# Experts' up products with copied weights as the stationary side, and no transposes of the hidden tile

### What is the reference?

```python
x = attention(q, k, v, a_re, a_im)          # 3072 tokens x 384
x = softplus(x @ w_in) @ w_out              # dense layer, d_ff = 2048
# experts: E = 8, D = 384, F = 1024
logits = x @ w_gate + modality_bias[modality_id]
e_idx = np.argmax(logits, axis=1)
gate_w = softmax(logits)[np.arange(N), e_idx]
for e in range(E):
    mask = e_idx == e
    h = np.maximum(x[mask] @ w1[e], 0.0)
    out[mask] = gate_w[mask, None] * (h @ w2[e])
```

### Which lines change?

Each step's up weights are copied from the ring to a tile of its own (`step_w1`, two of them in turn), the first half by ScalarE, the second by VectorE. Blocks of 128 x 128 of the copy are the stationary side of the up products and `xgT` is the moving one, so that `p1` holds the hidden tile with its features on the partitions; the ReLU writes it to `hidT`, of which there are two. The transposes of the hidden tile and VectorE's copies of them are gone. To make room, `at_row` lies in the second of the new tiles and `cmp` in an output tile.

```diff
-        at_row = sb("at_row", [P, NT, P])
+        step_w1 = [sb(f"step_w1_{i}", [P, KD, FE]) for i in range(2)]
+        at_row = step_w1[1][:, :, :].rearrange("p k (n r) -> p (k n) r", r=P)
...
-        hid = sb("hid", [P, FE])
-        hidT = sb("hidT", [P, FE])
+        hidT = [sb(f"hidT{i}", [P, FE]) for i in range(2)]
...
+        def put_w1(eng, copy, i, s, x):
+
+            place = eng.value_load(which_i[0:1, bass.ds(i, 1)], min_val=0, max_val=RING - 1)
+            need = eng.value_load(loads_i[0:1, bass.ds(i, 1)], min_val=1, max_val=NE)
+            eng.wait_ge(loaded, need)
+            wait(eng, up_done, i * 2 + x - 3)
+            half = slice(x * 512, (x + 1) * 512)
+            copy(step_w1[s][:, :, half], ring1[:, bass.ds(place, 1), :, half].rearrange("p o k f -> p (o k) f")
+                 ).then_inc(w1_put[x], 1)
...
-            def relus(i):
+            def copy(out, in_):
+                return act.activation(out, in_, ACT.Copy)
+
+            def relus(i, s, more=True):
                 for x in range(2):
                     act.wait_ge(up_done, i * 2 + x + 1)
                     if x == 0:
-                        wait(act, h_turned, i * 2)
-                    act.activation(hid[:, x * 512:(x + 1) * 512], p1[x][:, :], ACT.Relu).then_inc(relu_done, 1)
+                        wait(act, step_done, i)
+                    act.activation(hidT[s][:, x * 512:(x + 1) * 512], p1[x][:, :], ACT.Relu).then_inc(relu_done, 1)
+                    if x == 0 and more:
+                        put_w1(act, copy, i + 2, s, 0)
+
+            act.wait_ge(plan_ready, 1)
+            put_w1(act, copy, 0, 0, 0)
+            act.wait_ge(placed, 1)
+            put_w1(act, copy, 1, 1, 0)
...
             def up(i, s, x):
...
+                pe.wait_ge(w1_put[x], i + 1)
                 wait(pe, relu_done, i * 2 + x - 1)
-                for kk in range(KD):
-                    mm = pe.matmul(p1[x][:, :], xgT[s][:, kk * P:(kk + 1) * P],
-                                   ring1[:, bass.ds(place, 1), kk, x * 512:(x + 1) * 512].rearrange("p o f -> p (o f)"),
-                                   start=(kk == 0), stop=(kk == KD - 1))
+                for y in range(4):
+                    f0 = (x * 4 + y) * P
+                    for kk in range(KD):
+                        mm = pe.matmul(p1[x][:, y * P:(y + 1) * P], step_w1[s][:, kk, f0:f0 + P],
+                                       xgT[s][:, kk * P:(kk + 1) * P], start=(kk == 0), stop=(kk == KD - 1))
                 mm.then_inc(up_done, 1)
...
             def step(i, s, k):
 
                 up(i + 1, 1 - s, 0)
-                turn_h(i)
                 up(i + 1, 1 - s, 1)
                 turn_x(i + 2, s, k)
                 down(i, s)
...
             def step(i, s, k):
-                take_h(i, s)
                 take_x(i + 2, s)
+                put_w1(dve, nc.vector.tensor_copy, i + 2, s, 1)
                 if not isinstance(i, int) or i + 4 < STEPS:
                     point(i + 4, s)
                 keep(i + 1, 1 - s, k)
```

More of the change, by code:

```diff
@@ L1380, in route_and_experts @@
         steps = sb("steps", [P, 32])
-        cmp = sb("cmp", [P, 32 * NE])
         tiles = sb("tiles", [P, NE])
@@ L1405, in route_and_experts @@
         xgT = [sb(f"xgT{i}", [P, DM]) for i in range(2)]
-        hid = sb("hid", [P, FE])
-        hidT = sb("hidT", [P, FE])
+        hidT = [sb(f"hidT{i}", [P, FE]) for i in range(2)]
         o_sb = [sb(f"o_sb{i}", [P, DM]) for i in range(2)]
+        cmp = o_sb[1]
         px = ps("px", [P, 512])
@@ L1411, in route_and_experts @@
         p1 = [ps(f"p1_{i}", [P, 512]) for i in range(2)]
-        pht = [ps(f"pht{i}", [P, 512]) for i in range(2)]
         po = [ps(f"po{i}", [P, 512]) for i in range(2)]
@@ L1434, in route_and_experts @@
         relu_done = sem("relu_done")
-        h_turned = sem("h_turned")
-        h_taken = sem("h_taken")
+        w1_put = [sem(f"w1_put{x}") for x in range(2)]
         step_done = sem("step_done")
@@ L1534, in relus @@
                     if x == 0:
-                        wait(act, h_turned, i * 2)
-                    act.activation(hid[:, x * 512:(x + 1) * 512], p1[x][:, :], ACT.Relu).then_inc(relu_done, 1)
-            relus(0)
-            with act.Fori(1, STEPS) as i:
-                relus(i)
+                        wait(act, step_done, i)
[6 more added lines that the diff above has]
+            put_w1(act, copy, 1, 1, 0)
+            relus(0, 0)
+            with act.Fori(0, (STEPS - 3) // 2) as ip:
+                for s in range(2):
+                    relus(ip * 2 + s + 1, 1 - s)
+            relus(STEPS - 2, 1, False)
+            relus(STEPS - 1, 0, False)
         @block.tensor
@@ L1575, in up @@
             def up(i, s, x):
-                place = pe.value_load(which_i[0:1, bass.ds(i, 1)], min_val=0, max_val=RING - 1)
                 if x == 0:
-                    need = pe.value_load(loads_i[0:1, bass.ds(i, 1)], min_val=1, max_val=NE)
-                    pe.wait_ge(loaded, need)
                     pe.wait_ge(x_taken, i + 1)
+                pe.wait_ge(w1_put[x], i + 1)
                 wait(pe, relu_done, i * 2 + x - 1)
-                for kk in range(KD):
-                    mm = pe.matmul(p1[x][:, :], xgT[s][:, kk * P:(kk + 1) * P],
-                                   ring1[:, bass.ds(place, 1), kk, x * 512:(x + 1) * 512].rearrange("p o f -> p (o f)"),
-                                   start=(kk == 0), stop=(kk == KD - 1))
-                mm.then_inc(up_done, 1)
[L1589 to L1596, removed]
+                for y in range(4):
[3 more added lines that the diff above has]
+                                       xgT[s][:, kk * P:(kk + 1) * P], start=(kk == 0), stop=(kk == KD - 1))
+                mm.then_inc(up_done, 1)
             def down(i, s):
@@ L1603, in down @@
                     if kk % 4 == 0:
-                        pe.wait_ge(h_taken, i * 2 + kk // 4 + 1)
-                    mm = pe.matmul(po[s][:, 0:DM], hidT[:, kk * P:(kk + 1) * P],
+                        pe.wait_ge(relu_done, i * 2 + kk // 4 + 1)
+                    mm = pe.matmul(po[s][:, 0:DM], hidT[s][:, kk * P:(kk + 1) * P],
                                    ring2[:, bass.ds(place, 1), kk, :].rearrange("p o f -> p (o f)"),
@@ L1626, in _ @@
             up(STEPS - 1, 0, 0)
-            turn_h(STEPS - 2)
             up(STEPS - 1, 0, 1)
             down(STEPS - 2, 1)
-            turn_h(STEPS - 1)
             down(STEPS - 1, 0)
@@ L1698, in _ @@
             link(nc.vector.tensor_scalar(done_i[:, :], tiles_upto[:, :], 1.0, None, ALU.add))
-            link(nc.vector.tensor_tensor(cmp[:, :].rearrange("p (s e) -> p s e", e=NE),
+            link(nc.vector.tensor_tensor(cmp[:, 0:32 * NE].rearrange("p (s e) -> p s e", e=NE),
                                          view(tiles_upto, 0, [[0, 32], [1, NE]]), view(steps, 0, [[1, 32], [0, NE]]),
                                          ALU.is_le))
-            link(nc.vector.tensor_reduce(which[:, :], cmp[:, :].rearrange("p (s e) -> p s e", e=NE), AX, ALU.add))
+            link(nc.vector.tensor_reduce(which[:, :], cmp[:, 0:32 * NE].rearrange("p (s e) -> p s e", e=NE), AX, ALU.add))
             link(nc.vector.tensor_scalar(which[:, :], which[:, :], float(NE - 1), None, ALU.min))
@@ L1716, in take_x @@
                 nc.vector.tensor_copy(xgT[s][:, :], px[:, 0:DM]).then_inc(x_taken, 1)
[L1718 to L1723, removed]
             def finish(i, s):
@@ L1751, in _ @@
             link(nc.vector.tensor_copy(whole[:, :, 1:2].rearrange("p n o -> p (n o)").bitcast(F32), po[0][:, 32:32 + STEPS]))
+            dve.wait_ge(plan_ready, 1)
             take_x(0, 0)
+            put_w1(dve, nc.vector.tensor_copy, 0, 0, 1)
             point(2, 0)
@@ L1755, in _ @@
             take_x(1, 1)
+            put_w1(dve, nc.vector.tensor_copy, 1, 1, 1)
             point(3, 1)
@@ L1764, in _ @@
                 step(i, i % 2, (i + 1) // 2)
-            take_h(STEPS - 2, 1)
             keep(STEPS - 1, 0, STEPS // 2)
             finish(STEPS - 2, 1)
-            take_h(STEPS - 1, 0)
             finish(STEPS - 1, 0)
```

### What did one profiled run look like?

One profiled execution on the slowest core, in us unless ns is written; L12 is line 12 of the kernel. 1 busy time (PEld: TensorE's weight loads), 2 busy tenths in 40 slices (PEclk: granted clock), 3 DMA queues, 4 the chain that ended last, 5 costly groups with the idle time before them and its releaser, 6 DMA issues. The chain is left out here.

```text
span 1365.1 us, 29743 instructions
## 1 busy us (share of the span) xinstructions
PE 1213.3 (89%) x10525; PEld 848.5 (62%) x10526; DVE 850.2 (62%) x1501; ACT 633.8 (46%) x1171; POOL 514.5 (38%) x713
## 2 busy tenths in 40 slices
PE   1356879989999899999899999999999999999997
PEld 0246766767766667766667777777755555555554
DVE  6977989988998888988989984311512222222221
ACT  4555576676676576776676755434011111001110
POOL 2346647547537536366476450100011111111110
PEclk9766769999999999999999999999999999999999
DMA  3812212211312111222131200000585210001000
GB/s 94 248 36 54 54 36 54 53 48 37 83 37 58 46 48 37 75 44 65 24 78 30 60 13 22 10 12 12 197 309 210 95 60 30 31 27 33 20 15 1
DMA packets 124754, 85.16 MB, mean 62 GB/s; under 512 B 86056, under 2 KB 118902, under 8 KB 124240
## 3 DMA queue, kind: packets, MB, share of 16 engines
q1 hardware_dynamic: 120656, 74.00, 19.3%
q0 software_dynamic: 3968, 9.45, 2.1%
HBM read 70.63 MB, written 10.81 MB: 60 GB/s over the span
## 5 line engine op out<-in xcount | busy, mean ns | idle before, releaser
L1026 PE MATMUL ph<-xT,w_in_sb 128*128 128x256 f32 x1152 | 275.3, 387 | 0.3 <-DVE gT L1255 0.3
L1009 PE MATMUL acc<-w_out_sb,gT 128*128 128x392 f32 x768 | 274.4, 495 | 0.0
L1206 DVE TENSOR_TENSOR feat<-feat,decay 96x1536 f32<-96x1536 f32 x112 | 205.3, 1833 | 51.9 <-PE sc L935 47.4
L1026 PEld LDWEIGHTS ph<-xT,w_in_sb 128*128 128x128 f32 x1152 | 212.5, 191 | 32.8 <-issue 0.7
L1536 ACT ACTIVATE hid<-p 128x512 f32<-128x512 f32 x62 | 37.0, 597 | 337.0 <-PE pht L1594 248.0
L1009 PEld LDWEIGHTS acc<-w_out_sb,gT 128*128 128x128 f32 x768 | 140.9, 190 | 77.2
L1584 PE MATMUL p<-ring,xgT 128*128 x372 | 169.9, 593 | 2.2 <-DVE xgT L1716 1.3
L1605 PE MATMUL po<-ring,hidT 128*128 x496 | 165.2, 486 | 0.7 <-DVE hidT L1723 0.7
L389 POOL TENSOR_TENSOR scan<-total 128x64 f32<-128x64 f32 (+4 forms) x105 | 76.0, 723 | 232.6 <-ACT total L685 220.8
L609 POOL COPY attn<-near 32x384 f32<-32x384 f32 x64 | 92.5, 1445 | 146.4 <-DVE near L1212 143.6
L1605 PEld LDWEIGHTS po<-ring,hidT 128*128 128x128 f32 x496 | 91.9, 190 | 58.9 <-issue 1.4
(11 more groups left out here) (196 smaller groups left out, 2044.2 us busy)
## 6 DMA issues: line engine op xcount, KB each, us to landing
ring<-in_moe_w SPq DMA_DIRECT2D x16, 1536.0 KB, 13.1
ra<-in_a_re SPq DMA_DIRECT2D x32, 144.0 KB, 2.9
ra<-in_a_im SPq DMA_DIRECT2D x32, 144.0 KB, 3.0
rq<-in_q SPq DMA_DIRECT2D x32, 144.0 KB, 3.0
rk<-in_k SPq DMA_DIRECT2D x32, 144.0 KB, 3.0
rows<-in_q SPq DMA_DIRECT2D x64, 72.0 KB, 2.2
rows<-in_k SPq DMA_DIRECT2D x64, 72.0 KB, 2.3
vt<-in_v SPq DMA_DIRECT2D x64, 72.0 KB, 2.2
```

The lines of the kernel that those rows point to most:

```text
L1009: mm = pe.matmul(acc[t][:, 0:DM + NE], gT[:, par, f2 * TP + t * P:f2 * TP + (t + 1) * P], w_out_sb[:, 2 * j + f2, :], start=(j == 0 and f2 ...
L1026: mm = pe.matmul(ph[par][:, f2 * TP:(f2 + 1) * TP], w_in_sb[:, kk, (2 * j + f2) * P:(2 * j + f2 + 1) * P], xT[:, kk, p * TP:(p + 1) * TP], ...
L1206: nc.vector.tensor_mul(both, both, factor).then_inc(updated, 1)
```

### How long did it take before?

| what | value |
|---|---|
| median of 3 runs | 1368.51 us (1366.15 to 1373.32) |
| the profiled execution's own time | 1366.9 us |
| its span | 1365.1 us |
| granted TensorE clock, mean over the span | 0.956 |
| TensorE busy over the span | 1213.3 us (89%) |
| 1100 to 1300 us (steps): TensorE busy | 200 of 200 us, clock 1.00 |
| the same: VectorE, ScalarE, GpSimd busy | 45.2, 21.1, 34.9 us |

### What did the forecast say?

The prediction took TensorE to set the time where the change acts; −27.3 − 0.7 + 7.4 + 0.5 = −20.1 us gave 1348.4 us, predicted as 1348 us, between 1342 and 1356 us, with chance 0.90 for faster.

### What happened to the run time?

Faster: a run takes 1.6% less time than it did.

| what | before | after |
|---|---|---|
| median of 4 runs each | 1368.86 us (1366.15 to 1373.32) | 1348.89 us (1347.73 to 1350.54) |
| ratio, with its 95% interval | | 0.9844 [0.9824, 0.9865] |
| the profiled execution's own time | 1366.9 us | 1347.7 us |
| its span | 1365.1 us | 1345.7 us |
| TensorE busy over the span | 1213.3 us | 1200.3 us |

The account below looks back on a forecast made before the run.

Parts of the forecast that it names:

- TensorE no longer transposes the hidden tile: In each of 31 steps, the 0.88 us of transposes on TensorE goes: −27.3 us.
- the price of the swap: Up products: 48 instructions at 0.112 us, 5.38 us against 5.14 us before; +0.24 us a step, +7.4 us.
- What bounds the stage: Where the change acts, TensorE sets the time: a step of 11.51 us without a gap on TensorE.
- The rival of loads that don't hide: Up products: fresh weight loads not hidden behind 128 columns, some 0.19 us each; +96 us, 1465 us; slower had chance 0.05.
- The copies: Weight copies on ScalarE and VectorE, a step ahead with a whole step each: nothing on the path.
- The 0.70 us of waiting before the last down products: At the kernel's end, the wait for VectorE's copy of the last transposes goes: −0.7 us.
- The +0.5 us put down for the start: At the start, the new copies of weights were put at +0.5 us.

### Why was the prediction right?

The main cause of the measured outcome is that TensorE no longer transposes the hidden tile: 0.88 us in each of 31 steps, 27.3 us of TensorE's own time in a stage where TensorE has no gap. The 20.0 us of the medians are what is left of it after the price of the swap and small differences elsewhere. The cause is shown, not only read: with the transposes put back alone into the changed kernel, their output unread and waited for by nobody, a step went from 10.84 to 11.72 us and the kernel from 1348.9 to 1375.4 us.

Point by point:

- **What bounds the stage.** The prediction took TensorE for the limit of every step because its records leave no gap there. The step after is TensorE's sum again: 5.35 us of up products, 0.33 us of turning x, 5.16 us of down products, 10.84 us together.
- **The price of the swap.** A step's 12 up instructions of 512 columns became 48 of 128, each with a load of its own block of weights. The prediction put these at 0.112 us each, from fillers of the same shape (75 distances between starts in a row of 76), so +0.24 us a step and +7.4 us in all. Measured are 0.111 us and +0.21 us a step, 6.5 us. That the loads and not the moving columns set it is shown by the same kernel with 64 columns in place of 128, where the 48 took 5.30 us in place of 5.35, and by a row of the attention with blocks of 96 columns, which goes at 0.087 us an instruction, so that 0.110 us is no fixed price of an instruction.
- **The rival of loads that don't hide.** The prediction named +96 us if each load cost some 0.19 us. The record of a load has 192 ns, and 48 of them pass in 5.35 us; the records overlap, as the routing's 48 products with new blocks had shown, which passed in 5.54 us.
- **The copies.** The prediction put the copies on no path. The kernel before with the copies alone took 1369.84 us (ratio 1.0002, 0.9983 to 1.0020), and the change without its copies from step 2 on kept the step, 10.85 us against 10.84. They took 1.48 us on ScalarE and 1.22 us on VectorE, below the 1.83 us that the prediction had from another VectorE operation of that length.
- **The ends.** The 0.70 us of waiting before the last down products went, as forecast. The +0.5 us put down for the start came as −0.55 us: from the start of turning the first x to the first up products are 1.26 us after and 1.81 us before. With the copies alone it is 1.26 us too; there as in the change TensorE no longer reads the ring's slot and the load count into registers in that gap, which the prediction left out; that these reads alone make the difference was not tried. The second step's up products wait 0.22 us longer (1.09 against 0.87 us): VectorE's copy of the turned x starts 0.98 us after TensorE begins to turn it, against 0.60 us before. VectorE is idle ahead of it, and without the copies of weights from step 2 on it is 0.59 us again; what holds it up is not shown.

The sum by the trace: −27.3 + 6.5 − 0.7 + 0.2 = −21.3 us between the first up products and the end of the last down products, where 359.01 − 337.58 = 21.4 us were measured. Ahead of that stage the two profiled executions differ by 2.0 us the other way, mostly in fillers that ran at a lower clock in one of them; the fillers were not changed, and in four further kernels of this study the first 48 fillers ran at full clock. With the 0.55 us at the start, the parts that the change touches gained 22.0 us in the trace, 1.9 us more than the forecast of 20.1: the price of the loads was put 0.9 us too high, and the start 1.05 us the wrong way. The medians differ by 20.0 us, and the interval of their ratio, 18.5 to 24.1 us, holds both. That medians and forecast agree so closely is in part luck of the runs, whose range is 3 to 7 us; the step's pace, which repeats to a hundredth, is what bears the reading.

### What carries over to other kernels?

When the product of one matmul is the stationary side of the next, choose the first one's sides so that it comes out already turned; where TensorE is the limit, this saves the time that it spends on the transposes, here 0.88 us of a step of 11.51 us. The price is a load for every block, here 0.21 us a step, and it can be read from instructions of that shape elsewhere in the trace: take the distance between starts in a long row, not the duration of a load's record. The copies that make the new layout possible cost the steady step nothing here; they ran a step ahead, 1.2 to 1.5 us of a step of 10.84 us on each of two engines.

### What did the runs show of the hardware?

- A row of float32 products with a load each goes at 0.110 us with 64 columns and 0.111 us with 128, at a granted clock of 1.00, that is 2.4 GHz. With blocks of 96 columns and 48 moving columns it goes at 0.087 us, at the same clock: the columns of the block that is loaded set the pace.
- With 64 columns the granted clock fell to 0.50, that is 1.2 GHz, in the first up products of the stage, after fillers and two short waits (0.91 and 0.75 us) that with 128 columns left it at 1.00. It rose in the first down products. In the half-clock stretch a row of 48 took 1016.73 − 1006.43 = 10.30 us, 0.215 us each: the load's pace follows the granted clock. Later rows of 64 columns, each between down products, stayed at 1.00. The DMA engines, busy there at a share of 1.04 to 1.05, are not the difference: with 128 columns the share was 1.03 to 1.05 from 1005 to 1022 us, at a clock of 1.00. The fall was seen in the one execution that was profiled, and what brings it about was not tried.
